# Attention scores of two heads computed in four 64x64 quarters of TensorE's array

## The diff under test

Queries are stored as they come, without zeros, in one transfer. Each half's scores are made by two matmuls, one for each head, with 64 contraction rows and 64 output rows. `rows_of` puts the heads in the opposite order in the second half, so that the four matmuls of a step lie in the four quarters of the array. Each half has a bank of its own, and TensorE makes the scores of a step once those of the step before are kept. VectorE keeps the scores in the beat in which TensorE makes them, behind the normalisation. The bias has a copy for each half, and is built pair by pair from the pair before; two pairs are built ahead of the first scores. The mixing reads its blocks in the order that the rows now have.

```diff
@@ -111,10 +111,10 @@
         taps1 = place("taps1", [P, TAPS1, KW])
         taps2 = place("taps2", [P, TAPS2, KM])
 
-        q_tile = [place(f"q_tile{s}", [P, PAIRS, 2, 2, SUB]) for s in range(2)]
+        q_tile = [place(f"q_tile{s}", [P, PAIRS, P]) for s in range(2)]
         k_all = place("k_all", [P, PAIRS, SEQ])
         v_tile = [place(f"v_tile{s}", [P, MODEL]) for s in range(V_RING)]
-        bias = place("bias", [P, PAIRS, SEEN])
+        bias = place("bias", [P, 2, PAIRS, SEEN])
         identity = place("identity", [P, P])
         probs = [place(f"probs{r}", [P, 3 * P]) for r in range(RING)]
         neg_max = [place(f"neg_max{r}", [P, 2]) for r in range(RING)]
...
@@ -211,7 +210,12 @@
 
         def bias_of(hp, t, half):
             lo, hi = columns_of(t, half)
-            return bias[:, hp, lo - SUB * half:SEEN]
+            return bias[:, half, hp, lo - SUB * half:SEEN]
+
+        def rows_of(h, half):
+
+            at = SUB * (h ^ half)
+            return slice(at, at + SUB)
 
 
 
...
@@ -315,11 +319,7 @@
                 q, w = q_tile[tile % 2], width_of(t)
 
                 reach(sp, scores_done, PAIRS * (tile - 1))
-                for h in range(2):
-                    rows = slice(HEAD * h, HEAD * h + HEAD)
-                    sp.dma_start(q[rows, :, 0:w // SUB, h, :],
-                                 q_in[tile, rows, :, 0:w].rearrange("p a (u i) -> p a u i", i=SUB)).then_inc(
-                                     qk_loaded[tile % 2], 16)
+                sp.dma_start(q[:, :, 0:w], q_in[tile, :, :, 0:w]).then_inc(qk_loaded[tile % 2], 16)
                 sp.dma_start(k_all[:, :, P * t:P * t + w], k_in[tile, :, :, 0:w]).then_inc(
                     qk_loaded[tile % 2], 16)
 
...
@@ -602,9 +602,6 @@
 
         @block.vector
         def _(dve):
-            for s in range(2):
-                dve.memset(q_tile[s][HEAD:P, :, :, 0, :], 0.0).then_inc(q_zeroed, 1)
-                dve.memset(q_tile[s][0:HEAD, :, :, 1, :], 0.0).then_inc(q_zeroed, 1)
             for r in range(RING):
                 dve.memset(probs[r][:, SEEN:2 * P], 0.0).then_inc(probs_zeroed, 1)
             for turned_probs in probs_t:
...
@@ -612,10 +609,18 @@
                 dve.memset(turned_probs[SUB:P, 2 * P:3 * P], 0.0).then_inc(probs_zeroed, 1)
 
             def make_bias(hp):
-                for h in range(2):
-                    slope = 2.0 ** (-8.0 * (2 * hp + h + 1) / HEADS) / SCALE
-                    rows = slice(SUB * h, SUB * h + SUB)
-                    dve.tensor_scalar(bias[rows, hp, :], distance[rows, :], slope, None,
+                if hp == 0:
+                    dve.wait_ge(distance_made, 6)
+                    for half in range(2):
+                        for h in range(2):
+                            rows = rows_of(h, half)
+                            dve.tensor_scalar(bias[rows, half, 0, :], distance[rows, :],
+                                              2.0 ** (-8.0 * (h + 1) / HEADS) / SCALE, None,
+                                              ALU.mult).then_inc(bias_made, 1)
+                else:
+
+                    dve.wait_ge(bias_made, 3 + hp)
+                    dve.tensor_scalar(bias[:, :, hp, :], bias[:, :, hp - 1, :], 2.0 ** (-16.0 / HEADS), None,
                                       ALU.mult).then_inc(bias_made, 1)
 
             def scores(step, half):
...
@@ -632,7 +637,7 @@
                     dve.wait_ge(scores_done, step + 1)
                 (lo, hi), (to, end) = columns_of(t, half), packed(t, half)
                 ins = dve.tensor_tensor_reduce(
-                    probs[r][:, to:end], s_ps[step % 2][:, 2 * P * half + lo:2 * P * half + hi],
+                    probs[r][:, to:end], s_ps[half][:, lo - SUB * half:hi - SUB * half],
                     bias_of(hp, t, half), -SCALE, 3e38, ALU.add, ALU.min,
                     neg_max[r][:, half:half + 1])
                 if half == halves_of(t)[-1]:
...
@@ -671,16 +676,6 @@
             def after(step, d):
                 return None if step is None else step + d
 
-            def kept_now(step):
-
-                if step is None or step > 0 and last_of_run(step - 1):
-                    return None
-                return step + LOOK - 1
-
-            def kept_early(step):
-
-                return step + LOOK if step is not None and last_of_run(step) else None
-
             def low_of_panel(i):
 
                 n, at = P_OUT + i // 2, i % 2 * (PANEL // 2)
...
@@ -691,14 +686,12 @@
 
             def slot(step):
                 guard(after(step, AHEAD))
-                scores(kept_now(step), 0)
                 invert(after(step, AHEAD))
-                scores(kept_now(step), 1)
                 normalise(after(step, AHEAD), 0)
                 normalise(after(step, AHEAD), 1)
+                scores(after(step, LOOK), 0)
+                scores(after(step, LOOK), 1)
                 late_rows(step)
-                scores(kept_early(step), 0)
-                scores(kept_early(step), 1)
 
             def rows_low(step):
                 _, t, _ = where(step)
...
@@ -797,24 +790,23 @@
                 guard(after(step, AHEAD))
                 if here and j % 2 == 1:
                     earlier_tap(c, m, 1)
-                scores(kept_now(step), 0)
                 invert(after(step, AHEAD))
                 if here and j % 2 == 1:
                     earlier_tap(c, m, 0)
-                scores(kept_now(step), 1)
                 normalise(after(step, AHEAD), 0)
+                normalise(after(step, AHEAD), 1)
                 if here and j % 2 == 0:
                     dve.wait_ge(x2_hi_done, KM * c + m + 1)
                     keep_history(c, m)
                     own_tap(c, m)
-                normalise(after(step, AHEAD), 1)
+                scores(after(step, LOOK), 0)
                 if here and j % 2 == 0:
                     earlier_tap(c, m, 3)
                     x2_low(c, m)
+                scores(after(step, LOOK), 1)
+                if here and j % 2 == 0:
                     earlier_tap(c, m, 2)
                 late_rows(step)
-                scores(kept_early(step), 0)
-                scores(kept_early(step), 1)
 
             def beat(c, j, step):
                 if j >= DOWN0:
...
@@ -830,18 +822,17 @@
                 if c > 0 and 0 <= j - VAL0 - 1 < KM:
                     g2_low(c - 1, j - VAL0 - 1)
 
-            dve.wait_ge(distance_made, 6)
-            for hp in range(PAIRS):
+            for hp in range(2):
                 make_bias(hp)
-            dve.wait_ge(bias_made, 2 * PAIRS)
-            for half in range(2):
-                scores(0, half)
-            for half in range(2):
-                scores(1, half)
+                dve.wait_ge(bias_made, 4 + hp)
+                scores(hp, 0)
+                scores(hp, 1)
+            for hp in range(2, PAIRS):
+                make_bias(hp)
+            dve.wait_ge(bias_made, 3 + PAIRS)
             for step in range(AHEAD):
-                if step > 0:
-                    scores(step + 1, 0)
-                    scores(step + 1, 1)
+                scores(step + 2, 0)
+                scores(step + 2, 1)
                 guard(step)
                 invert(step)
                 normalise(step, 0)
...
@@ -854,15 +845,17 @@
                 _, t, hp = where(step)
                 tile = step // PAIRS
                 if hp == 0:
-                    pe.wait_ge(qk_loaded[tile % 2], 48 * (tile // 2 + 1))
-
-                reach(pe, scores_kept, step - 1)
+                    pe.wait_ge(qk_loaded[tile % 2], 32 * (tile // 2 + 1))
+
+                reach(pe, scores_kept, step)
                 first_key = P * (t - 1)
                 for half in halves_of(t):
                     lo, hi = columns_of(t, half)
-                    last = pe.matmul(s_ps[step % 2][:, 2 * P * half + lo:2 * P * half + hi],
-                                     q_tile[tile % 2][:, hp, half, :, :],
-                                     k_all[:, hp, first_key + lo:first_key + hi], start=True, stop=True)
+                    for h in range(2):
+                        head = slice(HEAD * h, HEAD * h + HEAD)
+                        last = pe.matmul(s_ps[half][rows_of(h, half), lo - SUB * half:hi - SUB * half],
+                                         q_tile[tile % 2][head, hp, SUB * half:SUB * half + SUB],
+                                         k_all[head, hp, first_key + lo:first_key + hi], start=True, stop=True)
                 last.then_inc(scores_done, 1)
 
             def turn(step):
...
@@ -881,6 +874,10 @@
                 elif n > PLAIN:
                     pe.wait_ge(x_lo_done, n - PLAIN)
 
+            def blocks_with(h, subs):
+
+                return slice(h, h + 1) if subs == 1 else slice(0, 4, 3) if h == 0 else slice(1, 3)
+
             def mix(step):
                 _, t, hp = where(step)
                 tile = step // PAIRS
...
@@ -891,7 +888,7 @@
                 pe.wait_ge(copied, step + 1)
```

(6 more changed lines are left out.)

## What the kernel has to compute

```python
def _attn_ref(q, k, v):
    scores = scale * np.matmul(q, k.transpose(0, 1, 3, 2))
    rel = pos[:, None] - pos[None, :]
    bias = slopes[:, None, None] * (-np.abs(rel))[None, :, :]      # slopes = 2 ** (-8 * (head + 1) / 8)
    mask = (rel >= 0) & (rel < 128)
    scores = np.where(mask, scores + bias[None], -1e9)
    attn = np.exp(scores - max) ; attn = attn / (sum + 1e-9)
    return np.matmul(attn, v)
...
def reference(...):
    x = attention, as [batch, row, 512]
    x = (h * sigmoid(conv3(h))) @ w_out, with h = relu(x @ w_in)   # 512 -> 1024 -> 512
    return (sigmoid(conv5(x)) * (x @ w_val)) @ w_out2
```

## The kernel as it stood

| | before |
|---|---|
| time, median of 3 runs | 445.5 us (445.47 to 445.7) |
| span of the profiled execution | 443.9 us |
| TensorE busy | 427.9 us, 96% |
| TensorE weight loads | 405.7 us, 91% |
| VectorE busy | 315.6 us, 71% |
| ScalarE busy | 281.2 us, 63% |
| GpSimd busy | 88.9 us, 20% |
| share of TensorE in the chain that ended last | 86% |

### One profiled run, no edit

The page is one execution under the profiler, slowest core; times in us unless marked ns, Lnnn a source line. Parts: engine busy times, 40 slices in busy tenths (PEclk is TensorE's granted clock), DMA queues, the critical chain, the costliest instruction groups (busy, mean ns, idle before and its releaser), DMA issues.

```text
span 443.9 us, 9606 instructions
## 1 busy us (share of the span) xinstructions
PE 427.9 (96%) x3344; PEld 405.7 (91%) x3344; DVE 315.6 (71%) x1122; ACT 281.2 (63%) x906; POOL 88.9 (20%) x125
## 2 busy tenths in 40 slices
PE   4889989989999999999999999999999999999997
PEld 3677779989999999999999999999999999999997
DVE  7665996889884776477883778468885678547760
ACT  3796874686667764486766865487676875276132
POOL 2021349865001400041000410023000230014000
PEclk9999998999999999999999999999999999999999
DMA  8959202002113002400213002130221000010002
GB/s 191 273 165 307 76 13 62 0 1 66 42 43 87 0 2 73 114 11 1 75 47 97 18 1 72 41 86 1 72 49 42 26 1 2 17 38 1 2 13 95
DMA packets 38928, 25.81 MB, mean 58 GB/s; under 512 B 22752, under 2 KB 35040, under 8 KB 38880
## 3 DMA queue, kind: packets, MB, share of 16 engines
q1 hardware_dynamic: 38880, 25.20, 20.6%
HBM read 20.47 MB, written 4.72 MB: 57 GB/s over the span
## 4 chain that ended last, share of the span: by engine, by line
PE 86%; DVE 5%; ACT 5%; DMA 1%; issue 1%; SPq 1%; DVEq 0%; ACTq 0%
PE bank L924 20%; PE bank L926 20%; PE bank L925 20%; PE bank L863 8%; PE bank L900 8%; PE bank L873 6%; PE bank L972 4%; DVE gate L784 2%; ACT probs L468 1%; DMA k_all<-k_t 1%; DVE probs L634 1%; ACT conv L530 1%; DVE conv L726 1%; SPq L320 1%; ACT bank L521 1%
## 5 line engine op out<-in xcount | busy, mean ns | idle before, releaser
L924 PE MATMUL bank<-g_hi,w_hi 128*128 128x288 f32 x384 | 121.3, 316 | 0.0
L925 PE MATMUL bank<-g_lo,w_hi 128*128 128x288 f32 x384 | 113.9, 297 | 0.0
L926 PE MATMUL bank<-g_hi,w_lo 128*128 128x288 f32 x384 | 113.7, 296 | 0.0
L435 POOL TENSOR_TENSOR g_lo<-conv,g_hi 128x288 fp32r<-128x288 f32 x64 | 52.6, 824 | 288.7 <-ACT g_hi L543 288.7
L924 PE MATMUL bank<-x_hi,w_hi 128*128 128x290 f32 (+1 forms) x352 | 104.7, 298 | 0.9 <-DVE conv L734 0.9
L926 PE MATMUL bank<-x_hi,w_lo 128*128 128x290 f32 (+1 forms) x352 | 104.0, 295 | 0.0
L925 PE MATMUL bank<-x_lo,w_hi 128*128 128x290 f32 (+1 forms) x352 | 103.7, 295 | 0.0
L726 DVE SCALAR_TENSOR_TENSOR conv<-bank,taps,conv 128x288 f32<-128x288 f32 (+1 forms) x128 | 65.7, 514 | 51.5 <-ACT conv L530 51.1
L468 ACT ACTIVATE probs<-probs,neg_max 128x192 f32<-128x192 f32 (+2 forms) x144 | 61.9, 431 | 19.8 <-DVE neg_max L634 19.2
L924 PEld LDWEIGHTS bank<-g_hi,w_hi 128*128 128x128 f32 x384 | 72.9, 190 | 0.8 <-issue 0.5
L926 PEld LDWEIGHTS bank<-g_hi,w_lo 128*128 128x128 f32 x384 | 73.0, 190 | 0.0
(11 more groups left out here) (53 smaller groups left out, 545.6 us busy)
## 6 DMA issues: line engine op xcount, KB each, us to landing
w_raw<-panels SPq DMA_DIRECT2D x12, 512.0 KB, 6.1
y_t<-y_sb SPq DMA_DIRECT2D x32, 144.0 KB, 1.7
q_tile<-q_t SPq DMA_DIRECT2D x32, 128.0 KB, 3.3
k_all<-k_t SPq DMA_DIRECT2D x16, 256.0 KB, 3.7
v_tile<-v_tiles SPq DMA_DIRECT2D x16, 256.0 KB, 2.9
q_tile<-q_t SPq DMA_DIRECT2D x8, 64.0 KB, 2.6
k_all<-k_t SPq DMA_DIRECT2D x4, 128.0 KB, 2.6
v_tile<-v_tiles SPq DMA_DIRECT2D x4, 128.0 KB, 2.6
```

What stands on the lines that cost most here:

```text
L435: pool.tensor_tensor(g1_lo[:, m, :], conv[n % DEPTH][:, :], g1_hi[:, m, :], ALU.subtract).then_inc(g1_lo_done, 1)
L924: pe.matmul(out, w_hi[:, p, col:col + P], hi(k), start=start, stop=False)
L925: pe.matmul(out, w_hi[:, p, col:col + P], lo(k), start=False, stop=False)
L926: last = pe.matmul(out, w_lo[:, p, col:col + P], hi(k), start=False, stop=stop)
```

## Forecast, written ahead of the run

The prediction took TensorE to bound the kernel where the change acts, and summed 445.5 + 18 (division) + 2 (VectorE's loop) - 2 (start) = 463.5 us. It forecast 462 us, between 446 and 469, slower 0.73.

## Measured

The edit cost 2.3% of the run time.

| | before | after |
|---|---|---|
| time, median | 445.47 us (5 runs) | 454.75 us (5 runs, 454.5 to 457.27) |
| ratio | 1 | 1.0227 (1.0202 to 1.0253) |
| span of the profiled execution | 443.9 us | 455.5 us |
| TensorE busy | 427.9 us | 436.6 us |
| TensorE weight loads | 405.7 us | 379.3 us |

The change makes the kernel 9.3 us slower by the medians (10.1 us by the ratio, in which the one long execution of 457.27 us weighs more). The profiled execution of after took 457.27 us, 2.5 us more than its median, so a difference of two spans overstates the loss by about that much.

A forecast was written before the change was run, and what follows sets the result against it.

The forecast's parts named there:

- a term of 18 us, for dividing the array: Scores in the 68 steps behind the first twelve: each pays 0.27 us for changing the array's division, 18 us in all.
- a wait put at 2 us: First twelve steps: VectorE, now waiting for the same step's scores, makes a loop that costs perhaps 2 us more.
- the step that failed: A step's scores on TensorE: quarter passes overlap two at a time, so eight passes again need 4 x 0.16 = 0.64 us.
- the strongest way to the other side: All four quarters run at once: eight passes in 0.32 us, a step 0.05 us shorter, 440 us; faster given 0.22.
- the 463.5 us of the prediction's sum: Whole kernel: 445.5 us before, plus 18 for the division, plus 2 for VectorE's loop, minus 2 at the start.
- the assumed 0.27 us: Division change around a block, read from the mixing: starts 0.10 us late and takes 0.17 us over its pace.
- gave back 2 us: At the kernel's start: the vanished zeroing and shorter bias work give back about 2 us.
- Both opposing terms of 2 us: VectorE's loop in the first twelve steps, about 2 us more; vanished zeroing and shorter bias work, about 2 us less.

The follow-up runs named there:

- the undivided one: Changed kernel with zero-padded queries, one 128x128 matmul per half and one copy of the bias, a bank per half and the new wait kept: 453.04 us, ratio 1.0188.

## Review

### Why the prediction was right on the direction and the range, and wrong on the cause

The forecast was 462 us, 446 to 469, slower with a chance of 0.73; the measured time is 454.75 us, against 445.47 before. The direction held for another reason than the one given, and that the time lies inside the range is luck: a term of 18 us, for dividing the array, was nearly empty, and a wait put at 2 us cost more than four times that.

**The main cause is TensorE's new wait.** The kernel before had two banks of PSUM (the memory into which TensorE writes) for the scores, by steps in turn, so TensorE could make a step's scores while VectorE had the last step's still to keep, that is to add the bias and free the bank. The change gives each half of the queries a bank, which leaves one set, and TensorE must wait until the step before is kept. Shown by one number: the kernel before, with VectorE keeping the scores in the beat in which they are made and nothing else changed, took 444.45 us; with TensorE's wait then moved from two steps back to one, it took 453.08 us, 8.6 us more. The idle time of TensorE's matmuls ahead of the scores, waiting for VectorE, went from 0.2 us in 1 place to 8.6 us in 16. Neither the quarters nor the new layout is in that pair.

**The account, by medians.** VectorE's order gives 1.0 us (445.45 to 444.45); the wait takes 8.6 (to 453.08); a bank for each half and the bias built pair by pair take nothing (453.04 with the array undivided); the quarters, with the second copy of the bias and the unpadded queries, take 1.7 (to 454.75), give or take 1.4. Together 9.3 us, which is the whole loss. The kernels were not all timed side by side, and half of the executions with VectorE's order alone had a mean granted clock of 0.996 and took 1.9 us longer. Counted at the full clock, the order gives 2.0 us and the wait takes 9.7; the sum is the same within 0.1 us.

**How many quarters work at once: the step that failed.** The prediction read from the mixing matmuls that passes (an fp32 matmul is made in two) overlap two at a time, so that eight would take 0.64 us. The mixing lies in two halves of the array and can't show more than two. When the changed kernel made each step's scores twice, the second set added 0.32 us for its eight passes (0.81 us against 0.49 from scores to next matmul): four at a time, 0.16 us a round, which is what the prediction had named as the strongest way to the other side. The changed kernel's trace shows it directly too: four passes start within 0.03 us. Where VectorE's order alone was changed and each half's scores were made in only the two quarters on the diagonal, the block took 0.79 us and the kernel 465.45 us, close to the 463.5 us of the prediction's sum. The prediction gave 440 us for four quarters at once; they came, and the kernel is slower all the same, by the wait, the short tile and a price of the division above the assumed 0.27 us. The Trainium skill, "TensorE: Matmul & The Clock Gate", section "Part 3: Packing small matmuls — row/col tiling", says that small matmuls at different tile positions of the array run concurrently; the changed kernel's trace agrees, with its four starts within 0.03 us.

**The price of the division: right in kind, too low in size.** The prediction put 0.27 us on entering and leaving, from the mixing. In the changed kernel transposes take 0.42 us up to the scores against 0.33 before, and from the scores to the point at which the blocks' matmuls are back at their pace it takes 0.60 us, of which 0.32 are passes: 0.09 + 0.28 = 0.37 us. The Trainium skill, "TensorEngine Tiling (Array Packing)", section "Tiling Modes", says that a change of tiling mode drains TensorE. The trace agrees: behind quarter passes of 0.32 us the next matmul starts 0.49 us after the scores did, so later than the passes by 0.17 us; in the kernel before it starts 0.52 us after them, while their four passes over the whole array take 0.65 us, so earlier by 0.13 us. With 0.33 us saved on passes and 0.37 paid, a full tile's step costs 0.04 us more, not 0.27 us: the term of 68 x 0.27 = 18 us was nearly empty, and only 64 steps have their scores between the blocks' matmuls. It was over-sized because the saving was denied, not because the price was invented.

**The short tile, which the sum did not tell apart.** The last tile of a batch has 64 queries, one half, so only two quarters work: four passes take as long as eight, the full price of the division is paid, and the whole array had needed only two passes. Each such step costs 1.13 us against 0.79. Making these scores over the whole array brought the changed kernel from 454.75 to 451.22 us. Since the quarters as a whole cost 1.7 us, they gained some 2 us elsewhere. A gain must lie in the first 65 us: in the profiled executions the changed kernel is 0.5 us ahead of the undivided one at that point and takes 5.4 us more from there on, where the medians differ by only 1.7. That it comes from the zeroing of the queries, which falls away, is argued from the first scores' start (4.91 us, not 5.60) and not shown.

**The wait for VectorE was seen and priced at 2 us, where it cost 8.6.** The prediction put it down to VectorE's order and looked for it in the first twelve steps alone. The order is harmless with two sets of banks. In the pair that differs by the wait alone, the profiled executions lie 3.7 us apart behind the first twelve steps, 6.7 us at 65 us and 9.0 us at the end, so more than half of the loss came behind the steps in which it was looked for. It bites where a run of attention steps starts and VectorE has other work still to do: there 1.34 us lie between transposes and scores, where 0.42 us are usual. Two sets of banks in the first twelve steps of the changed kernel gave 2.5 us back (452.27 us).

**The start.** The prediction gave back 2 us for the vanished zeroing and the shorter work on the bias. The bias built pair by pair, on top of VectorE's order, took 445.41 us, no less than the 444.45 us of the order alone, and at equal granted clock the two are level (445.3 us each at 0.996). So what the bias gave did not last; for the zeroing no run stands alone. Both opposing terms of 2 us were guesses.

**Not settled: TensorE's lower pace at the start.** In the changed kernel's profiled execution sixteen mixing passes take 1.90 us at 24.4 us, and 1.03 us from 29 us on, though the granted clock in the rows reads 1.00 in both stretches. Added matmuls at the start brought the full pace by 15 us and the kernel to 456.68 us. They also held back the first transposes by 3.5 us, which was won back by 37 us; so the run does not tell what the pace costs. The pair that shows the main cause has no quarters, and comes to its full pace by 17 us even with the new wait.

Two sets of banks for the quarters in the woven steps were not tried: each half would need its two sets in one bank, with TensorE writing it while VectorE reads it. Whether the quarters would win without the wait is open. With the short tile over the whole array and two sets of banks in the first twelve steps the changed kernel took 447.99 us, 0.5% above the kernel before, and its matmuls still stood idle for VectorE ahead of the scores for 4.7 us in 10 places. Against the quarters stand 0.04 us in each full tile's woven step, about 2 us in all (an estimate from that step's 0.04 us).

### What to carry to other kernels

Count buffers ahead of flops: a change that rearranges the banks of PSUM for a faster matmul may halve the depth between TensorE and the engine that empties it, and the new wait can cost more than the matmul ever did. A division of the array pays only where a block's saving is above the price of entering and leaving it (here it was not: 0.33 us saved against 0.37 us paid), and only for steps that fill all its parts. How far parts overlap has to be read from a case that has as many parts; two halves say nothing of four quarters. When a time is made of terms, a total inside the range does not show that the terms are right: here one was far too large and another far too small.
